# Small products of a chunked recurrence take 64 columns each, and the first chunks' work is put in another order

**Profile.** The page is one execution under the profiler, slowest core; times in us unless marked ns, Lnnn a source line. Parts: engine busy times, 40 slices in busy tenths (PEclk is TensorE's granted clock), DMA queues, the critical chain, the costliest instruction groups (busy, mean ns, idle before and its releaser), DMA issues.

```text
span 1454.4 us, 37111 instructions
## 1 busy us (share of the span) xinstructions
PE 1392.4 (96%) x14209; PEld 1274.7 (88%) x14210; DVE 1025.5 (71%) x1924; ACT 346.1 (24%) x811; POOL 382.1 (26%) x462
## 2 busy tenths in 40 slices
PE   5799999999999999998999999999999999999996
PEld 5789898988899999997899999999999999999996
DVE  5567776654666656658877777777777777777774
ACT  2345555442011111113211111111111111111110
POOL 1000101012544444356321212121212122222225
PEclk7999999999999999999999999999999999999998
DMA  6544554343533333010000000000000000000003
GB/s 136 109 99 107 124 107 100 77 138 108 188 115 110 109 109 104 24 34 23 12 11 22 16 16 22 11 22 11 22 11 22 11 22 11 22 11 22 11 18 112
DMA packets 101978, 85.70 MB, mean 59 GB/s; under 512 B 57520, under 2 KB 93488, under 8 KB 101872
## 3 DMA queue, kind: packets, MB, share of 16 engines
q1 hardware_dynamic: 84464, 51.52, 14.3%
q10 hardware_dynamic: 14336, 22.95, 4.8%
q0 software_dynamic: 3072, 9.71, 1.9%
HBM read 67.97 MB, written 16.18 MB: 58 GB/s over the span
## 4 chain that ended last, share of the span: by engine, by line
PE 91%; DVE 4%; ACT 2%; DMA 1%; issue 1%; SPq 0%; another core or an unknown queue 0%; ACTq 0%; POOLq 0%; POOL 0%; DVEq 0%
PE bank L982 23%; PE bank L980 23%; PE bank L981 23%; PE bank L751 14%; PE bank L1016 2%; PE bank L866 2%; PE bank L869 1%; PE bank L886 1%; ACT R L1176 1%; PE bank L987 1%; DMA kq_sb<-in_kq_dram 1%; PE bank L877 1%; DVE sums L1813 1%; DVE x_mixed L1800 0%; DMA kt_sb<-in_kt_dram 0%
## 5 line engine op out<-in xcount | busy, mean ns | idle before, releaser
L1828 DVE SCALAR_TENSOR_TENSOR y_all<-bank,aux_all,y_all 128x384 f32<-128x384 f32 x360 | 217.8, 615 | 107.2 <-PE bank L982 100.5
L1813 DVE TENSOR_TENSOR sums<-bank,sums 128x512 f32<-128x512 f32 x336 | 223.6, 688 | 60.0 <-PE bank L982 47.0
L980 PE MATMUL bank<-v2h,gTh 128*128 128x384 f32 x768 | 257.4, 335 | 1.8 <-DVE y_all L1828 0.7
L982 PE MATMUL bank<-v2h,gTl 128*128 128x384 f32 x768 | 257.2, 335 | 0.0
L1375 ACT ACTIVATE gTh<-sums 128x512 fp32r<-128x512 f32 x192 | 111.0, 625 | 614.3 <-PE bank L982 610.5
L981 PE MATMUL bank<-v2l,gTh 128*128 128x384 f32 x768 | 256.9, 334 | 0.0
L628 POOL TENSOR_TENSOR w_split_sb<-w_raw,w_split_sb 128x384 fp32r<-128x384 f32 (+1 forms) x98 | 110.3, 1171 | 155.4 <-ACT w_split_sb L1329 143.3
L980 PEld LDWEIGHTS bank<-v2h,gTh 128*128 128x128 f32 x768 | 144.2, 188 | 4.6 <-DVE y_all L1828 1.0
L981 PEld LDWEIGHTS bank<-v2l,gTh 128*128 128x128 f32 x768 | 144.2, 188 | 1.8
L982 PEld LDWEIGHTS bank<-v2h,gTl 128*128 128x128 f32 x768 | 144.2, 188 | 0.0
L1817 DVE SCALAR_TENSOR_TENSOR gTl<-sums,gTh 128x512 fp32r<-128x512 f32 x192 | 139.4, 767 | 5.0 <-ACT gTh L1375 1.6
(11 more groups left out here) (239 smaller groups left out, 2789.7 us busy)
## 6 DMA issues: line engine op xcount, KB each, us to landing
w_raw<-in_moe_w_dram ACTq DMA_DIRECT2D x13, 1536.0 KB, 6.3
xs_in<-x_rows SPq DMA_DIRECT2D x31, 203.0 KB, 2.4
v_raw<-in_moe_w_dram SPq DMA_DIRECT2D x15, 384.0 KB, 3.2
kq_sb<-in_kq_dram SPq DMA_DIRECT2D x28, 192.0 KB, 4.0
kt_sb<-in_kt_dram SPq DMA_DIRECT2D x24, 196.0 KB, 3.4
vt_sb<-in_vt_dram SPq DMA_DIRECT2D x24, 192.0 KB, 4.0
vA_raw<-in_moe_w_dram SPq DMA_DIRECT2D x15, 256.0 KB, 2.6
kq_sb<-in_kq_dram SPq DMA_DIRECT2D x14, 256.0 KB, 4.3
```

The source lines that it names most:

```text
L980: pe.matmul(dst, lh, rh, start=first, stop=False)
L982: return pe.matmul(dst, ll, rh, start=False, stop=last)
L1813: dve.tensor_tensor(out_, x, y, ALU.add).then_inc(sum_ok, 1)
L1828: dve.scalar_tensor_tensor(out=a, in0=src, scalar=share, in1=a, op0=ALU.mult, op1=ALU.add).then_inc(acc_ok, 1)
```

**Starting point.**

| | us |
|---|---|
| median of 3 runs | 1444.76 (1443.43 to 1446.5) |
| the profiled execution, its own time | 1456.23 |
| its span | 1454.4 |
| TensorE busy / weight loads | 1392.4 (96%) / 1274.7 (88%) |
| VectorE busy | 1025.5 (71%) |
| ScalarE busy | 346.1 (24%) |
| GpSimd busy | 382.1 (26%) |
| chain that ended last | TensorE 91%, VectorE 4%, ScalarE 2%, DMA 1% |

**Computes.**

```python
k_n = k / (np.linalg.norm(k, axis=-1, keepdims=True) + 1e-06)
for t in range(S):
    kt, vt, bt = (k_n[:, :, t], v[:, :, t], beta[:, :, t, None])
    y[:, :, t] = np.einsum('bhd,bhde->bhe', q[:, :, t], state)
    v_old = np.einsum('bhde,bhd->bhe', state, kt)
    state = state + bt[:, :, :, None] * np.einsum('bhd,bhe->bhde', kt, vt - v_old)
...
logits = x @ w_gate                       # experts 1: e_idx = argmax
h = np.maximum(x[mask] @ w1[e], 0.0)
out[mask] = gate_w[mask, None] * eom[mask, e, None] * (h @ w2[e])
...
h = np.maximum(x @ w1[e], 0.0)            # experts 2: all four, weighted
out += p[:, e:e + 1] * (h @ w2[e])
```

**Patch.**

- The products of `level16` and `level32` (32 columns each) now move the pair's own columns and the next pair's, 64 together; the second half of the result falls on the place of the next pair, whose own product then overwrites it. The last pair keeps 32.
- predict, solve, advance and read_out (48 columns) move 64: the pair's own 48 and the first 16 of the next. Results lie 64 columns apart in the PSUM bank instead of 48, and VectorE and ScalarE read 48 of each 64. The eighth pair of each group keeps 48.
- ScalarE's queue issues the loads of the second chunk's keys and of the first chunk's queries later; ScalarE scales the first chunk's Gram matrix and writes its blocks before it squares the second chunk's keys; SyncE waits for another load before the second chunk's.
- SyncE's queue: the keys of the fourth chunk are loaded ahead of the way back of the second inverse (`blocks_in(1)`); the fifth chunk's token-major keys and the fourth's queries move ahead of steps of the third chunk's blocks.
- VectorE in chunk 0: the join of the next inverse's first level (`level16_taken(1)`) comes before the last substitution steps and `join_left(2)`; the ranks' constants and the shares are made at the chunk's end.

```diff
--- before.py
+++ after.py
@@ -468,7 +468,7 @@
             load_kt(0, 0)
             load_kt(0, 1)
             sp.dma_start(beta_sb[:], beta.rearrange("p (c h) -> p c h", h=NPAIR)).then_inc(beta_in, 16)
-            sp.wait_ge(k_in[0], 32)
+            sp.wait_ge(kt_in[0], 32)
             load_kt(1, 0)
             load_kt(1, 1)
             sp.dma_start(const_sb[:], const).then_inc(const_in, 16)
@@ -490,15 +490,15 @@
             sp.dma_start(wg[:], gates).then_inc(wg_in, 16)
             load_q(2, 0)
             load_q(2, 1)
-            blocks_in(1)
-            blocks_written(2)
             load_k(3, 0)
             load_k(3, 1)
-            blocks_out(2)
+            blocks_in(1)
             load_kt(4, 0)
             load_kt(4, 1)
+            blocks_written(2)
             load_q(3, 0)
             load_q(3, 1)
+            blocks_out(2)
             load_vt(1, 0)
             load_vt(1, 1)
             load_padding()
@@ -789,6 +789,17 @@
                         last = mul(bank[1][half_rows(a), CH * (h % NH):CH * (h % NH) + CH], kq_h[:, 0], kq_h[:, 1])
                 last.then_inc(p_mm, 1)
 
+
+
+            def with_next(h):
+                return slice(h, min(h + 2, NPAIR))
+
+            def two_heads(tile, a, h, x0, x1):
+                return tile[half_rows(a), with_next(h)].rearrange("p h (b x) -> p (h b) x", b=2)[:, :, x0:x1]
+
+            def level_out(a, h):
+                return bank[2][half_rows(a), 32 * h:min(32 * h + 64, 32 * NPAIR)]
+
             def level16_left(n):
                 pe.wait_ge(r_ok, 2 * n + 2)
                 pe.wait_ge(x16_ok, n + 1)
@@ -796,42 +807,45 @@
                     pe.wait_ge(y32_ok, n)
                 for h in range(NPAIR):
                     for a in HALVES:
-                        odd = X16[half_rows(a), h].rearrange("p (b x) -> p b x", b=2)[:, :, 0:BS]
-                        last = mul(bank[2][half_rows(a), 32 * h:32 * h + 32], R[half_rows(a), n % NR, h], odd)
+                        last = mul(level_out(a, h), R[half_rows(a), n % NR, h], two_heads(X16, a, h, 0, BS))
                 last.then_inc(z16_mm, 1)
 
             def level16_right(n):
                 pe.wait_ge(z16_ok, n + 1)
                 for h in range(NPAIR):
                     for a in HALVES:
-                        even = Y[half_rows(a), n % NY, h].rearrange("p (b x) -> p b x", b=2)[:, :, BS:2 * BS]
-                        last = mul(bank[2][half_rows(a), 32 * h:32 * h + 32], Z16[half_rows(a), h], even)
+                        last = mul(level_out(a, h), Z16[half_rows(a), h], two_heads(Y[:, n % NY], a, h, BS, 2 * BS))
                 last.then_inc(y16_mm, 1)
 
             def level32_left(n):
                 pe.wait_ge(x32_ok, n + 1)
                 for h in range(NPAIR):
                     for a in HALVES:
-                        last = mul(bank[2][half_rows(a), 32 * h:32 * h + 32], R[half_rows(a), n % NR, h], X32[half_rows(a), h])
+                        last = mul(level_out(a, h), R[half_rows(a), n % NR, h], X32[half_rows(a), with_next(h)])
                 last.then_inc(z32_mm, 1)
 
             def level32_right(n):
                 pe.wait_ge(z32_ok, n + 1)
                 for h in range(NPAIR):
                     for a in HALVES:
-                        last = mul(bank[2][half_rows(a), 32 * h:32 * h + 32], Z32[half_rows(a), h],
-                                   Y[half_rows(a), n % NY, h, 32:64])
+                        last = mul(level_out(a, h), Z32[half_rows(a), h], Y[half_rows(a), n % NY, with_next(h), 32:64])
                 last.then_inc(y32_mm, 1)
 
-            def small(p, h):
-                return slice(D * (h % NH), D * (h % NH) + D)
+
+            def wide(h):
+                return CH if h % NH < NH - 1 else D
+
+            def small(b, a, h):
+                return bank[b][half_rows(a), CH * (h % NH):CH * (h % NH) + wide(h)]
+
+            def columns(tile, a, h):
+                return tile[half_rows(a)].rearrange("p h d -> p (h d)")[:, D * h:D * h + wide(h)]
 
             def predict(c, p):
                 pe.wait_ge(s_ok, 2 * c + p - 1)
                 for h in heads(p):
                     for a in HALVES:
-                        last = mul(bank[3 + p][half_rows(a), small(p, h)], kq_sb[half_rows(a), c % NKQ, 0, h],
-                                   state[half_rows(a), c % 2, h])
+                        last = mul(small(3 + p, a, h), kq_sb[half_rows(a), c % NKQ, 0, h], columns(state[:, c % 2], a, h))
                 last.then_inc(e_mm, 1)
 
             def solve(c, p):
@@ -843,16 +857,15 @@
                     pe.wait_ge(e_ok, 2 * c + p - 1)
                 for h in heads(p):
                     for a in HALVES:
-                        e = vt_sb[half_rows(a), 0, h] if c == 0 else err[half_rows(a), h]
-                        last = mul(bank[3 + p][half_rows(a), small(p, h)], Y[half_rows(a), c % NY, h], e)
+                        e = columns(vt_sb[:, 0] if c == 0 else err, a, h)
+                        last = mul(small(3 + p, a, h), Y[half_rows(a), c % NY, h], e)
                 last.then_inc(f_mm, 1)
 
             def advance(c, p):
                 pe.wait_ge(delta_ok, 2 * c + p + 1)
                 for h in heads(p):
                     for a in HALVES:
-                        last = mul(bank[3 + p][half_rows(a), small(p, h)], kt_sb[half_rows(a), c % NKT, D * h:D * h + CH],
-                                   delta[half_rows(a), h])
+                        last = mul(small(3 + p, a, h), kt_sb[half_rows(a), c % NKT, D * h:D * h + CH], columns(delta, a, h))
                 last.then_inc(s_mm, 1)
 
             def read_out(c, p):
@@ -863,11 +876,11 @@
                 for h in heads(p):
                     if c >= 1:
                         for a in HALVES:
-                            pe.matmul(bank[5 + p][half_rows(a), small(p, h)], kq_sb[half_rows(a), c % NKQ, 1, h],
-                                      state[half_rows(a), c % 2, h], start=True, stop=False)
+                            pe.matmul(small(5 + p, a, h), kq_sb[half_rows(a), c % NKQ, 1, h],
+                                      columns(state[:, c % 2], a, h), start=True, stop=False)
                     for a in HALVES:
-                        last = pe.matmul(bank[5 + p][half_rows(a), small(p, h)], PT[half_rows(a), c % NPT, h],
-                                         delta[half_rows(a), h], start=(c == 0), stop=True)
+                        last = pe.matmul(small(5 + p, a, h), PT[half_rows(a), c % NPT, h], columns(delta, a, h),
+                                         start=(c == 0), stop=True)
                 last.then_inc(read_mm, 1)
 
             def gates_turned(c):
@@ -1211,7 +1224,8 @@
                 act.wait_ge(read_mm, 2 * c + p + 1)
                 if c >= NST:
                     act.wait_ge(scattered[c % NST], 16 * NP * (c // NST))
-                act.copy(rows_st[:, c % NST, p, 0:DM], bank[5 + p][:, 0:DM]).then_inc(x_ok, 1)
+                act.copy(rows_st[:, c % NST, p, 0:DM].rearrange("q (h d) -> q h d", d=D),
+                         bank[5 + p][:].rearrange("q (h x) -> q h x", x=CH)[:, :, 0:D]).then_inc(x_ok, 1)
 
             def gates_taken(c):
                 act.wait_ge(xt_mm, c + 1)
@@ -1232,18 +1246,18 @@
 
             for a in range(2):
                 act.dma_start(kq_sb[HALVES[a]:HALVES[a] + D, 0, 0], kq[0, a, 0, 0:D]).then_inc(k_in[0], 16)
-            for a in range(2):
-                act.dma_start(kq_sb[HALVES[a]:HALVES[a] + CH, 1, 0], kq[1, a, 0]).then_inc(k_in[1], 16)
-            for a in range(2):
-                act.dma_start(kq_sb[HALVES[a]:HALVES[a] + D, 0, 1], kq[0, a, 1, 0:D]).then_inc(q_in[0], 16)
             act.wait_ge(ones_ok, 1)
             act.activation(norms[:, 1, 0:1], ones[:, 0:1], ACT.Sqrt)
             squares(0)
+            for a in range(2):
+                act.dma_start(kq_sb[HALVES[a]:HALVES[a] + CH, 1, 0], kq[1, a, 0]).then_inc(k_in[1], 16)
             root(0)
+            for a in range(2):
+                act.dma_start(kq_sb[HALVES[a]:HALVES[a] + D, 0, 1], kq[0, a, 1, 0:D]).then_inc(q_in[0], 16)
+            gram_scaled(0, 0)
+            blocks_written(0)
             squares(1)
-            gram_scaled(0, 0)
             root(1)
-            blocks_written(0)
             gram_scaled(1, 0)
             gram_scaled(1, 1)
             blocks_written(1)
@@ -1507,7 +1521,7 @@
                 dve.tensor_tensor(at_, at_, bank[2][:].rearrange("p (h x) -> p h x", x=32), ALU.add).then_inc(y32_ok, 1)
 
             def small(p):
-                return bank[3 + p][:, 0:NH * D].rearrange("q (h d) -> q h d", d=D)
+                return bank[3 + p][:].rearrange("q (h x) -> q h x", x=CH)[:, :, 0:D]
 
             def error_taken(c, p):
                 hs = slice(NH * p, NH * p + NH)
@@ -1634,9 +1648,6 @@
                     blocks_turned(c + 1)
                     state_taken(c, 0)
                     state_taken(c, 1)
-                if c == 0:
```

(9 more changed lines are left out.)

**Effect.** About level: a run takes 0.32% less time than it did.

| | before | after |
|---|---|---|
| median, in one comparison (us) | 1444.26 (1440.65 to 1449.49, 15 runs) | 1440.55 (1436.17 to 1443.34, 15 runs) |
| ratio | | 0.9968, 95% interval 0.9955 to 0.998 |
| span of the profiled execution | 1454.4 | 1440.8 |
| TensorE / VectorE / ScalarE busy | 1392.4 / 1025.5 / 346.1 | 1386.1 / 1025.7 / 346.3 |

The kernel is 3.7 us faster in that comparison; two later ones, on two chips, gave 0.9951 (0.9933 to 0.9969) and 0.9931 (0.9905 to 0.9956). 1432 us was forecast, with 1424 to 1440 as the range. The two profiled executions differ by 13.6 us.

The account below looks back on a forecast made before the run. The whole span was taken as bound by TensorE, with idle or slow time in the first 90 us. Terms of -6.5, about -2.8, -1.5 and perhaps -2 us summed to about -13 us: 1432 us, range 1424 to 1440.

Parts of the forecast that it names:

- Nearly the whole wait of 6.75 us goes: -6.5 us: Before the fourth chunk's Gram product: loading its keys ahead of the second inverse removes nearly all TensorE's wait, -6.5 us.
- the three terms: First 90 us: TensorE's wait for the fourth chunk's keys -6.5 us, for VectorE about -2.8, ScalarE's start -1.5.
- the queue of the next inverse: Next inverse's queue: named with VectorE as what may take back some of the about 13 us gain; no size given.
- The start: -1.5 us: At the very start: ScalarE's 3.41 us wait for the second chunk's keys shrinks; VectorE's order keeps part, -1.5 us.
- Less idling gives back perhaps 2 us: After the two TensorE waits: the lower clock comes after idling, so less idling gives back perhaps 2 us.
- VectorE's wait: -2.8 us: Chunk 0: TensorE's 3.42 us wait for VectorE shrinks with substitution steps, join and shares moved later, about -2.8 us.
- The wider products should be about free: Small TensorE products: both widths near 29 ns a record, so wider ones bring neither gain nor cost by themselves.
- The strongest way to slower: If columns or overlapping results set the rate, 32-column groups double, time ends near 1515 us; slower given 0.04.
- If wider products hold the clock, a few more microseconds come; I count little of it: Later clock dips, 0.91 in 240 to 260 us: wider products holding 1.00 would gain a few microseconds, little counted.

**Why the prediction was wrong.**

The direction was right and the size was not. Forecast was 1432 us, 12.8 us below 1444.76 us; measured was 3.7 us (1444.26 to 1440.55 us, ratio 0.9968, interval 0.9955 to 0.998), and 7.0 and 7.4 us in two later comparisons in which the changed kernel took 1442.17 and 1439.79 us and the kernel before 1449.19 and 1447.18. The gain has two halves. On one chip the reordering was worth 4.1 us on top of the wider products, and the wider products of the inverse's two levels 3.8 us on top of the reordering, by keeping TensorE's clock up.

The forecast of the reordering can be followed chunk by chunk. The table has how much earlier each chunk is solved: the means of three profiles of the changed kernel against four with the old order (the kernel before, its repeat, and the wider products alone twice; the last chunk without the profile of before).

| solved earlier by (us) | forecast, without the 2 us for the clock | measured |
|---|---|---|
| chunk 0 | 8.0 | 3.0 |
| chunk 1 | 10.8 | 5.7 |
| chunk 2 | 10.8 | 2.9 |
| chunk 11 | 10.8 | 4.0 |

**"Nearly the whole wait of 6.75 us goes: -6.5 us": this is the step that failed, for what shares SyncE's queue with the moved load.** The wait is gone, but of the 10.8 us of the three terms only 2.9 are left behind chunk 2. The main cause is that SyncE's one queue, which also carries the inverses to DRAM and back, gained next to nothing by the change: it issues the read of chunk 2's inverse at 82.03 us (80.71 and 80.81 in two more profiles), against 81.09 in a repeat of the kernel before, although chunk 1 is solved 4.9 us earlier. Its new order costs time in two places.

*Before chunk 0.* In all ten profiles with the new queue order, the keys now loaded ahead of the second inverse keep the DMA engines full (busy share 0.99 to 1.08 from 40 to 44 us, as the profile counts it, against 0.31 to 0.86 in the eight with the old order). TensorE stands still there for 1.9 to 3.6 us, inside a product and with no releaser in the profile. The second join of the first inverse starts 9.0 to 10.6 us after the first, against 8.0 in most profiles with the old order. In nine of the ten the clock is low after it, which puts off the solve of chunk 0 by 1.5 us in the changed kernel (9.8 to 10.1 us from join to solve, against 8.6 in the one profile at full clock). Why TensorE stands still was not shown. In eight of the ten it resumes within 0.3 us after the store of the second inverse is confirmed, for which it does not wait in the program; that its own instructions arrive late while the DMA engines are full would fit, and no run tests it. With the old start kept, chunk 0 was solved at 57.1 and 57.5 us, so about 4 of the 6.5 us arrived there.

*Between chunk 1 and chunk 2.* The Gram blocks of chunk 2 are read at 61.96 us, 6.4 us later than in the repeat of before, and VectorE waits 2.42 us for them. The inverse is therefore written at 77.39 us, only 1.4 us earlier than the 78.81 of the repeat. It may be read back 4.6 us later instead of 2.3, takes 5.1 us to issue, and reaches VectorE at 88.77 us after an idle time of 2.35 us. The queries loaded behind it then hold TensorE for 1.25 us. About half of what was won by chunk 1 is lost within this one chunk (a third to two thirds, by the pair of profiles taken). Two changes of the kernel show that the queue does it. With the next chunk's keys and queries loaded early and the start put back, the wait for the queries was gone, but the inverse came no earlier: chunk 1 was solved at 78.9 us and chunk 2 still at 107.4. With half of the inverse's transfers on ScalarE's queue as well, its turn through DRAM fell from 12.8 us to 10.5 and 11.0, and chunk 2 was solved at 104.7 and 106.0 in two profiles, though chunk 1 came later, at 80.1 and 80.9. Part of that last difference is the clock, which fell at 79 and 89 us in the first kernel and not in the second.

The forecast named "the queue of the next inverse" as something that may take a little back and put no number on it. The rows for it were there: 8 transfers of 0.45 us and more each way, and two stores to wait for, on one queue.

With the queue's order alone on top of the wider products, chunk 0 was solved about 4 us earlier (57.1 against 61.4 us) and chunk 1 not at all (87.2 against 87.3), because TensorE then waited 8.5 us for VectorE in one piece. So this term also needed VectorE's order behind it, which the change has.

**"The start: -1.5 us" was wrong.** ScalarE's wait is shorter, but the second chunk's keys now arrive late: TensorE waits 4.96 us for them at 13.9 us. The first join of the first inverse starts at 38.0 to 39.5 us in the five profiles with the new start and at 36.2 to 38.5 us in the thirteen with the old one. The change without its new start took 1439.86 us, 0.9954 of before, and solved chunk 1 at 81.0 us against 81.3 to 82.5 with it; the two did not run on the same chip. The new start gave nothing measurable.

**"Less idling gives back perhaps 2 us" of clock** cannot be priced by itself. From 44 to 100 us the clock was low for about 14 us in the kernel before and for 3 to 7 us in the changed one, so this came and is in the table's measured figures; what the three waits gave is less by it.

**"VectorE's wait: -2.8 us" was right in size.** With that part alone on top of the width, chunk 1 was solved 2.9 us earlier (84.4 against 87.3), and in the table 2.7 us are won from chunk 0 to chunk 1.

**"The wider products should be about free": right.** 64 records take 2.0 us at 32, 48 and 64 columns, and nothing ran slower for results that overlap. At 96 columns they take 2.70 us and the kernel 1465.04 us, 1.0115 of before. The strongest way to slower, 32-column groups doubling to 1515 us, lies beyond that edge and did not happen.

**"If wider products hold the clock, a few more microseconds come; I count little of it": this was undervalued.** Width alone gave 0.9983 and 0.9969 on two chips (both intervals below 1), and in the timed runs a mean granted clock of 0.985 against 0.981. The levels' products alone gave 0.9966, the four products of the recurrence alone 0.9987 (interval to 1.0006). The traces show two places where it acts. After the long standstills of the first 100 us, the clock is low for less time: about 3.4 us near 47 us in the changed kernel, about 7 with its levels back at 32 columns, and about 14 with all products narrow. And between 100 and 320 us it does not fall at all. All five dips there, in four of the five profiles with 32-column levels, begin at the end of a standstill of TensorE or within 2 us after it; the standstills are 0.9 to 1.65 us long and have no releaser in the profile (in the profile of before, each is two pieces of 0.43 to 0.45 us). Two more of the same length in these profiles had no dip behind them. With 64-column levels there are 19 standstills of 0.8 to 1.3 us, and the clock stays at 1.00 behind all of them.

The kernel before loses time in these dips, which come in some executions and in varying places: its 35 runs in one comparison spread from 1439.35 to 1456.02 us and follow the clock (correlation -0.87). That may also be why the gain differs between comparisons: the changed kernel's medians lie within 2.4 us of each other, those of the kernel before within 4.9.

**The profile was read as typical.** The profiled execution of before had a span of 1454.4 us, a repeat of the same kernel 1442.3; 10.3 of these 12.1 us had arisen when the last chunk was solved (336.8 against 326.5 us), in part in a stretch with the clock at 0.91 from 220 to 260 us and TensorE less busy there too (18.53 of 20 us from 240 us, against 20.00). The difference of 13.6 us between the spans of before and after would have seemed to confirm the forecast.

Open: why TensorE stands still inside a product when the DMA engines are full, near 47 us and more briefly later. Nor was it shown why wider products keep the clock from falling; only that they do.

**What to carry to other kernels.**

A wait taken from a chain of engines is worth only the distance to the next thing that arrives on its own schedule: before summing waits, follow the next two stages back and write down when each of their inputs can be there at the earliest, above all what goes out to DRAM and back on one queue. A load moved forward in a queue moves everything behind it back. Where small products are bound by a fixed rate per instruction, columns up to that bound are free, and here they were worth as much as the reordering. Compare the profiled execution's time with the timed runs before reading small differences from it; when it lies outside them, its dips are not typical of the kernel.

**What the runs showed of the hardware.**

- With the inverse's products at 32 columns, the granted clock fell after standstills of TensorE as short as 0.9 us (two of 0.43 and 0.44 us, 0.3 us apart, before the dip at 227 us of the kernel before), although TensorE was over 90% busy in the window of 20 us around that dip (0.91 with 19.02 of 20 us busy). Such dips between 100 and 320 us stand in four profiles of five. With these products at 64 columns none does, in twelve profiles of eight kernels, and none with them at 96 in one.
- From 320 to 360 us, where the recurrence ends, the clock was below 1.00 in nine of these twelve profiles too.
- In the same order of work and after the same standstill near 47 us, the clock stayed low for about 3.4 us in the three profiles of the changed kernel, for about 7 us in the one with its levels at 32 columns, and for about 14 us in the one with all products as narrow as before.
- Two products of 64 rows on different halves of the array take 29 ns a record at 32, 48 and 64 columns, and 39 ns at 96.
- A store of 128 KB to DRAM, waited for before it is read back, took 1.7 to 4.9 us from its issue until the read could be issued. That of the second inverse took 1.7 to 2.3 us in the eight profiles with the old queue order and 2.4 to 4.9 in the ten with the new one, where more loads go ahead of it.
- Eight transfers of 16 KB each took 4.6 to 5.3 us to issue from SyncE's queue (the read back of chunk 2's inverse), and four of them 1.8 us.
